# Spreading two batches' reciprocal roots over the partitions by one float32r pass of a high and a low part

### Which function is being tuned?

```python
# attention: q, k, v of (4, 8, 576, 64)
scores = scale * np.matmul(q, k.transpose(0, 1, 3, 2))
ret = scores * Dmat[None, :, :, :]          # Dmat: gamma ** (i - j) where i >= j, else 0
attn = np.matmul(ret, v)                    # -> x of (2304, 512)
# first dense block, d_ff 1536
rms = np.sqrt(np.mean(x * x, axis=-1, keepdims=True) + 1e-06)
xn = x / rms * rms_g
g = xn @ w_gate
silu = g * (1.0 / (1.0 + np.exp(-g)))
x = silu * (xn @ w_val) @ w_out
# second dense block, d_ff 2048
h = x @ w_in
g = np.where(h >= 1, h, np.where(h <= -1, 0.0, (h + 1) ** 2 / 4.0))
out = g @ w_out
```

### Which lines change?

For batches 2 and 3, VectorE (`parts`) rounds the reciprocal root to float32r (`rhi`) and computes `rinv - rhi` on the partitions where `minus` is -1, and `rinv` (rounded) where it is 0. `minus` is -1 on partitions 0, 32, 64 and 96 alone, so those rows hold the low part and their neighbours 1, 33, 65 and 97 the high one. `pick2` is one in both rows, and one float32r matmul per quarter (`spread_two`) adds the two, in place of one float32 matmul. `two_rows` fills the two constants in the attention, behind the states of unit 3. `parts(0)` stands in step 2 and `parts(1)` in step 4, both ahead of `c22_c21` of the step. The new tiles lie in the space of `rinv0`, `rinv1` and `ident_s`.

```diff
--- before.py
+++ after.py
@@ -218,8 +218,8 @@
         cdec_s = place("cdec_s", [NP], z_tab + 96)
         kdec_s = place("kdec_s", [NH], z_tab + 128)
 
-        def follow(name, shape, at, end):
-            t = place(name, shape, at[0])
+        def follow(name, shape, at, end, dt=F32):
+            t = place(name, shape, at[0], dt)
             n = 4
             for d in shape:
                 n *= d
@@ -244,7 +244,15 @@
         rinv = [follow(f"rinv{i}", [Q4], at, z_a21) for i in range(NB)]
         ones = follow("ones", [32], at, z_a21)
         pick = follow("pick", [4, P], at, z_a21)
+
+        pick2 = follow("pick2", [4, P], at, z_a21, F32R)
+        minus = follow("minus", [1], at, z_a21)
         ident_s = follow("ident_s", [P], at, z_a21)
+
+        z_r = z_rest + 2 * KB * SEQ * 4 + NP * C * 4
+        rhi = [place("rhi", [Q4], z_r, F32R)] * 2
+        rpair = [place("rpair0", [Q4], z_r + Q4 * 4, F32R), place("rpair1", [Q4], at[0] - P * 4, F32R)]
+        assert at[0] - P * 4 + Q4 * 4 <= z_a21
 
 
         pair = [ctx.enter_context(nc.psum_tensor(f"pair{i}", [P, 2, BANK], F32)) for i in range(4)]
@@ -293,6 +301,8 @@
         s_ss = sem("s_ss")
         s_rms = sem("s_rms")
         s_ri = sem("s_ri")
+        s_two = sem("s_two")
+        s_parts = sem("s_parts")
         s_bc = sem("s_bc")
         s_xn = sem("s_xn")
 
@@ -768,6 +778,13 @@
                                    start=True, stop=True)
                 mm.then_inc(s_bc, 1)
 
+            def spread_two(i, o, quarters):
+
+                pe.wait_ge(s_parts, 2 * (i + 1))
+                for n, j in enumerate(quarters):
+                    mm = pe.matmul(o[:, n * Q4:(n + 1) * Q4], pick2[:, j, :], rpair[i][:, :], start=True, stop=True)
+                mm.then_inc(s_bc, 1)
+
             def spread_half(b, th):
                 if th:
                     pe.wait_ge(s_xn, KB * (2 * b + 1))
@@ -839,7 +856,7 @@
 
                     pe.wait_ge(s_d, 4 * g)
                     for th in range(2):
-                        spread(NORM_AT.index(g) + 2, pair[R][:, th, :], (2 * th, 2 * th + 1))
+                        spread_two(NORM_AT.index(g), pair[R][:, th, :], (2 * th, 2 * th + 1))
 
                 combined(g, 1)
                 if g == GB:
@@ -1586,6 +1603,25 @@
                 dve.tensor_tensor(xc[T][:, i, 1, :, :], t_raw(T, i),
                                   xc[T][:, i, 0, :, :].bitcast(F32), ALU.subtract).then_inc(s_xld, 1)
 
+            def two_rows():
+                dve.memset(minus[:, :], 0.0).then_inc(s_two, 1)
+                dve.memset(pick2[:, :, :].bitcast(F32), 0.0).then_inc(s_two, 1)
+                dve.wait_ge(s_two, 2)
+                for j in range(4):
+                    dve.memset(minus[32 * j:32 * j + 1, :], -1.0).then_inc(s_two, 1)
+                    dve.memset(pick2[32 * j:32 * j + 2, j, :].bitcast(F32), 1.0).then_inc(s_two, 1)
+
+            def parts(i):
+
+                dve.wait_ge(s_ri, i + 3)
+                if i:
+                    dve.wait_ge(s_parts, 2 * i)
+                dve.tensor_copy(rhi[i][:, :], rinv[i + 2][:, :]).then_inc(s_parts, 1)
+                dve.wait_ge(s_two, 10)
+                dve.wait_ge(s_parts, 2 * i + 1)
+                dve.scalar_tensor_tensor(out=rpair[i][:, :], in0=rhi[i][:, :].bitcast(F32), scalar=minus[:, 0:1],
+                                         in1=rinv[i + 2][:, :], op0=ALU.mult, op1=ALU.add).then_inc(s_parts, 1)
+
             for u in range(NA):
                 masked(u)
 
@@ -1593,6 +1629,8 @@
                     norm_half((u - 7) // 4, (u - 7) % 4)
                 next_states(u)
 
+                if u == 3:
+                    two_rows()
                 if u == 9:
                     tile_sum(0, T1)
                     tile_sum(0, T2)
@@ -1842,6 +1880,10 @@
                 if g == 0:
                     for i in (T2, B22, T3, T4):
                         token_lo(1, i)
+                if g == 2:
+                    parts(0)
+                if g == 4:
+                    parts(1)
                 if g in (7, 9):
                     tile_sums(2 + (g - 7) // 2)
                 if g == 2 * UB + 5:
```

### What did one profiled run look like?

One profiled execution on the slowest core, in us unless ns is written; L12 is line 12 of the kernel. 1 busy time (PEld: TensorE's weight loads), 2 busy tenths in 40 slices (PEclk: granted clock), 3 DMA queues, 4 the chain that ended last, 5 costly groups with the idle time before them and its releaser, 6 DMA issues.

```text
span 860.7 us, 17850 instructions
## 1 busy us (share of the span) xinstructions
PE 850.8 (99%) x7332; PEld 829.3 (96%) x7332; DVE 659.1 (77%) x883; ACT 490.2 (57%) x736; POOL 162.5 (19%) x107
## 2 busy tenths in 40 slices
PE   8999999999999999999999999999999999999998
PEld 5889999999999999999999999999999889999998
DVE  4689966477965776988767999766667988888884
ACT  3657644455654566545334579887778945333331
POOL 0326263444863565000000000000000000000000
PEclk9999999999999999999999999999999999999999
DMA  9893232333335433553251004342446564444441
GB/s 255 252 261 100 78 102 80 104 105 105 105 104 160 137 127 126 187 166 95 71 165 31 21 28 133 139 159 98 145 159 232 185 195 147 125 140 129 124 127 70
DMA packets 109008, 113.46 MB, mean 132 GB/s; under 512 B 6784, under 2 KB 85696, under 8 KB 108928
## 3 DMA queue, kind: packets, MB, share of 16 engines
q1 hardware_dynamic: 108928, 112.33, 41.5%
HBM read 74.55 MB, written 37.75 MB: 130 GB/s over the span
## 4 chain that ended last, share of the span: by engine, by line
PE 94%; DVE 2%; issue 1%; SPq 1%; ACT 1%; DMA 1%; DVEq 0%; ACTq 0%
PE pair L805 17%; PE pair L807 17%; PE pair L806 17%; PE pair L999 5%; PE pair L1001 5%; PE pair L1000 5%; PE pair L895 5%; PE pair L897 5%; PE pair L896 5%; PE pair L738 2%; PE pair L686 2%; PE pair L750 2%; PE pair L970 2%; PE pair L969 2%; PE pair L971 2%; PE pair L712 1%
## 5 line engine op out<-in xcount | busy, mean ns | idle before, releaser
L805 PE MATMUL pair<-xc,wc 128*128 128x288 f32 x672 | 199.6, 297 | 1.0 <-ACT cp L1141 0.8
L806 PE MATMUL pair<-xc,wc 128*128 128x288 f32 x672 | 198.2, 295 | 0.0
L807 PE MATMUL pair<-xc,wc 128*128 128x288 f32 x672 | 197.6, 294 | 0.0
L1141 ACT ACTIVATE cp<-pair 128x576 f32<-128x576 f32 x160 | 103.6, 647 | 153.5 <-PE pair L807 148.2
L2076 POOL TENSOR_TENSOR wc<-wt,wc 128x512 fp32r<-128x512 f32 x78 | 123.2, 1603 | 117.0 <-ACT wc L1068 103.2
L805 PE MATMUL pair<-xc,wr 128*128 128x288 f32 x448 | 132.8, 297 | 0.5 <-ACT cp L1141 0.4
L806 PE MATMUL pair<-xc,wr 128*128 128x288 f32 x448 | 132.2, 295 | 0.0
L807 PE MATMUL pair<-xc,wr 128*128 128x288 f32 x448 | 131.7, 294 | 0.0
L805 PEld LDWEIGHTS pair<-xc,wc 128*128 128x128 f32 x672 | 125.9, 187 | 2.2 <-issue 1.9
L807 PEld LDWEIGHTS pair<-xc,wc 128*128 128x128 f32 x672 | 126.5, 188 | 0.0
L806 PEld LDWEIGHTS pair<-xc,wc 128*128 128x128 f32 x672 | 126.1, 188 | 0.0
(11 more groups left out here) (154 smaller groups left out, 1690.4 us busy)
## 6 DMA issues: line engine op xcount, KB each, us to landing
b_scratch<-cb SPq DMA_DIRECT2D x32, 576.0 KB, 2.9
a_scratch<-cb SPq DMA_DIRECT2D x24, 576.0 KB, 2.9
y<-a_scratch SPq DMA_DIRECT2D x16, 864.0 KB, 6.1
wt<-wB SPq DMA_DIRECT2D x72, 128.0 KB, 2.8
bt<-b_scratch SPq DMA_DIRECT2D x28, 256.0 KB, 2.7
bt<-b_scratch SPq DMA_DIRECT2D x56, 128.0 KB, 2.9
a_k<-kT SPq DMA_DIRECT2D x16, 288.0 KB, 5.4
a_q<-qT SPq DMA_DIRECT2D x16, 288.0 KB, 4.7
```

The costliest lines, as they stand in the source:

```text
L805: pe.matmul(o, wh, xh, start=FIRST[i] and j == 0, stop=False, skip_group_check=True)
L806: pe.matmul(o, wh, xl, start=False, stop=False, skip_group_check=True)
L807: mm = pe.matmul(o, wl, xh, start=False, stop=j == 1, skip_group_check=True)
L1141: act.activation(copied(g, n)[:, :, :], pair[(X, Q, X, X)[n]][:, :, 0:HALF], ACT.Copy).then_inc(s_c, 1)
```

### How fast was the old version?

| | |
|---|---|
| device time, median of 3 | 862.27 us (860.19 to 870.14) |
| the profiled execution | 862.5 us, its span 860.7 us |
| granted TensorE clock | 0.998 |
| TensorE products (PE) | 850.8 us busy, 99% |
| weight loads (PEld) | 829.3 us, 96% |
| VectorE (DVE) | 659.1 us, 77% |
| ScalarE (ACT) | 490.2 us, 57% |
| GpSimd (POOL) | 162.5 us, 19% |
| chain that ended last | PE 94%, DVE 2% |

### Did it help?

The edit cost 0.81% of the run time.

| | before | after |
|---|---|---|
| device time, median | 861.54 us (857.73 to 870.14, 22 runs) | 869.12 us (866.08 to 872.83, 22 runs) |
| ratio to before | | 1.0081, 95% interval 1.0065 to 1.0096 |
| span of the profiled execution | 860.7 us | 868.1 us, granted clock 0.996 |
| VectorE busy | 659.1 us | 666.0 us |

The change makes the kernel 7.6 us slower by the medians, 7.0 us by the ratio. These are the lines of the timeline of after (all engines) that answer to the earlier trace rows, but around step 3, where the same happens as around step 5. L1619 and L1622 are the new copy and subtraction; L1767 and L1770 are the two adds that close the step.

A forecast was written before the change was run, and what follows sets the result against it. TensorE was taken to bound the kernel nearly everywhere. Fills 0.5 plus VectorE pairs 1.4 less spread gain 0.6 made 1.3 us more, 863.5 us; the strongest opposite case ended at 861.5 us, and over 1% either way was not expected.

The forecast's parts named there:

- the dependent pair: VectorE's copy and subtraction ahead of the closing adds of steps 2 and 4: 0.7 us each, 1.4 us added to TensorE's wait.
- a clock loss: Whole kernel: a change of over 1% would need this or a broken rhythm, to which no row points.
- The gain of the spread: Dense steps 3 and 5: four passes replace eight, giving back 0.5 us per spread, counted as 0.3 each, 0.6 in all.
- slow short passes: The two spreads: if float32r passes of 144 columns run no faster per column than float32, the gain is nil.
- The fills: Attention, behind unit 3's states: ten VectorE fills take 2.3 us in a 1.81 us gap; next mask product 0.5 us late.

### Why was the prediction wrong?

The forecast was 863.5 us, 1.3 us more than before; it came out at 869.1 against 861.5, 7.6 us more. The direction was right and the main place of the loss too, TensorE's wait ahead of the two spreads. The size was wrong, for one missing term and one that follows from it.

**The main cause.** The added copy and subtraction stand between VectorE's weight sums, which set off a burst of three GpSimd operations, and the adds that TensorE waits for. Operations of VectorE that read two SBUF tiles are held up there by GpSimd: the subtraction took 1.35 us instead of 0.37, and the add of two SBUF tiles behind it 1.81 us instead of 0.75. TensorE's wait ahead of each of the two spreads grew from about 0.2 us to 2.6 us. With only GpSimd's burst held back and all else as in the change, the durations were 0.37 and 0.75 us, the waits 0.62 and 0.74 us, and the kernel took 861.55 us (1.0010 of before). The Trainium skill says, in "SBUF — State Buffer", section "Who interferes with whom", that a VectorE instruction with two SBUF inputs contends with a GpSimd one that reads SBUF, and that issue order decides who blocks. The traces agree: a delay of 0.9 to 1.1 us per operation, and none (0.74 us) for the last add, whose second operand lies in PSUM, in the midst of the same burst.

**Why the kernel before did not pay it.** These are rows of before, around an add of step 1 and around the end of step 4 (POOL is GpSimd, DVE VectorE):

```profile
103.72 7.73 POOL L2076 TENSOR_TENSOR wc<-wt,wc 128x512 fp32r<-128x512 f32 x5 [16.41 <-ACT wc L1068]
106.30 1.48 DVE L1729 TENSOR_TENSOR cb<-cp,cp 128x576 f32<-128x576 f32 x1 [0.88 <-ACT cp L1141]
...
142.39 0.75 DVE L1729 TENSOR_TENSOR cb<-cp,cp 128x576 f32<-128x576 f32 x1
142.62 4.16 POOL L2076 TENSOR_TENSOR wc<-wt,wc 128x512 fp32r<-128x512 f32 x3 [9.18 <-ACT wc L1068]
143.06 0.74 DVE L1732 TENSOR_TENSOR cb<-cp,pair 128x576 f32<-128x576 f32 x1
```

The add of two SBUF tiles started at 142.39, and GpSimd's first operation at 142.62: the add was already running, and the one behind it reads SBUF once. The change pushed that add behind GpSimd's arrival. So the harm was not only in the work added (0.6 us per step) but also in an old operation that it displaced. The price lay in the trace of before: in step 1, where GpSimd was at work, the same add took 1.48 us instead of 0.75 (106.30), and a weight sum of step 2 took 1.10 us instead of 0.68.

**The step that failed** is "the dependent pair 0.7. It is added to TensorE's wait in full, twice: 1.4 us". The pair itself was sized well: without GpSimd it takes 0.62 us from the start of the copy to the start of the add. But both durations were taken from rows in which an operand lay in PSUM (the state updates with 64 elements and the last add), and the add behind the pair was taken to keep its 0.75 us. In place of 0.7 us the way from the last product pass to the spread grew by 2.66 and 2.67 us, so that 1.4 us should have been 5.3. With the burst held back it grew by 0.63 and 0.84 us, together 1.5 us against the 1.4 of the forecast: the step failed by GpSimd alone.

**The term that was left out** is the clock. The prediction set a clock loss aside as something "that no row points to". With waits of 2.6 us the granted clock fell from 1.0 to 0.5 for 3.4 us behind one of the two waits in the profiled execution. Over 22 runs the median granted clock of the kernel is 0.996, where that of before is 1.0 (29 runs on one chip). A fall of 3.4 us to half takes 0.002 off the mean clock (1.7 of 869 us), so the difference is that of two falls, an estimate of 3.4 us. How many of them lie behind the two waits in each run is not shown: in the profiled execution it was one, and another lay in the attention, where before has falls too. With TensorE kept busy by 18 useless passes in each wait, the clock was 1.0 and the time 866.28 us, ratio 1.0061: 1.7 us come back by the ratios and 2.8 by the medians (the intervals overlap), 1.5 in the two changed steps and their neighbours, though the last add is as late as ever. On this the Trainium skill, "TensorE: Matmul & The Clock Gate", section "HAM oscillation — how this bites in real kernels", tells of waits that re-throttle the engine so that the next tile starts cold. The trace agrees, with passes 0.24 us apart behind the wait against 0.13; the waits of the page are longer, 3 to 5 us for a DMA, and here 2.6 us were enough.

**The gain of the spread** was forecast at 0.5 us each by the pace of 0.12 us a pass and then cut to 0.3 for fear of slow short passes. It is 0.48: the four passes take 0.50 to 0.51 us to the next product. With the copy and subtraction a step earlier, this gain showed in full: the four steps from the first add of step 2 to that of step 6 took 46.43 us instead of 47.51, and the kernel 859.25 us, 0.9981 of before.

**The fills** were forecast to take 2.3 us in a gap of 1.8 and to cost 0.5. They took 1.6 us and fitted: the small fills start two by two every 0.25 us. With the fills alone the kernel had a ratio of 1.0016 (0.9998 to 1.0035), with the same 47.5 us in the four steps. A cost of some tenths can't be told.

**The sum in hindsight:** 2 x (2.67 - 0.48) = 4.4 us from the two waits less the shorter spreads (2.67 is the growth of the distance from the last product pass to the spread in step 5, 0.20 to 2.87 us), and 3.4 us from two falls of the clock, in all 7.8 us; measured are 7.6 by the medians and 7.0 by the ratio. The first term is read from the trace; the second is the estimate above, and the run with the useless passes gives 1.7 to 2.8 us for it.

### What carries over to other kernels?

Before small VectorE work is put ahead of something that TensorE waits for, look at what GpSimd does in that window and how many operands each VectorE operation there reads from SBUF; price each at about 1 us more, as here beside GpSimd operations of 1.3 us, and count the old operations that are pushed into the burst too. Look for the same operation elsewhere in the trace with GpSimd at work, since its price may stand there already. Put such work a step earlier, in an idle stretch of VectorE, or ahead of the instruction that sets GpSimd off: with the copy and subtraction ahead of the weight sums, the same instructions took 5.6 us less in the four steps. A wait of TensorE can bring a fall of the clock on top: here waits of 2.6 us did in three of four places, 3.9 us in two of two, and 1.4 to 1.5 us in none of two. It can be hidden by independent products: with the spread two products later, VectorE was as late as ever, TensorE waited for nothing, and the four steps took 46.04 us instead of 53.32.

### What was not expected of the hardware?

- A VectorE operation that reads two SBUF tiles pays for meeting GpSimd however short it is: 0.37 us became 1.35, and the same operation made twice paid twice (1.35 and 1.25 us). No idle moment of VectorE is needed: an add that started right behind another operation still took 1.84 us instead of 0.75.
- The copy of one SBUF tile, with a single input, is not free of it: it took 0.41 to 0.67 us in six of the seven places where GpSimd was at work, 0.24 in the seventh, and 0.23 otherwise.
- A float32r pass of 144 columns has nearly the pace of a float32 one: in the spread they start 0.11 us apart behind the first, against 0.12. Nearly the whole gain is that there are half as many.
- The fall of the clock is not the same in every execution. With nearly equal waits (2.65 and 2.58 us) it came behind the second one only, and with the old spread kept it came behind both.
